# A 4-byte column of constants gets 64 bytes: every tensor behind it moves up by 32 bytes

## Chip, core and metric

One core of a Trainium2 chip runs the whole program in one launch. The metric is device time in microseconds (us), median of several executions; less is better.

## What is computed

Attention over 32 heads (4 batches, 8 heads, 576 positions of 64) with a memory term, and behind it two feed-forward layers on the 2304 x 512 result, all in fp32:

```python
a = softmax(causal(q @ k.T / 8)); local = a @ v
mem = (phi(q) @ M_prev) / (phi(q) @ z_prev)
x = (g * mem + (1 - g) * local)            # 2304 tokens x 512

h = x @ w_in                               # 512 -> 2048, layer 1
x = where(h >= 1, h, where(h <= -1, 0, (h + 1)**2 / 4)) @ w_out

h = x @ w_in2                              # layer 2
out = (max(h, 0) + alpha * min(h, 0)) @ w_out2
```

## The kernel before, in words

**Attention** (up to about 280 us of the trace) works through 16 pairs of heads in plain fp32 on TensorE, with VectorE (DVE), ScalarE (ACT) and GpSimd (POOL) around it. While it runs, twelve of the sixteen slices of layer 1's weights are already loaded and split.

**Feed-forward.** The tokens form four blocks of 512 and a short one of 256. In each layer a block passes sixteen slices f of the inner dimension. `hidden` (line 823) makes `hid` for one slice, `project` (line 877) adds the slice's share to `y`. To keep fp32's accuracy at a faster matmul format, each operand is split in a high and a low part (dtype float32r), and each product is made of three matmuls: high x high, high x low, low x high. So one slice is 4 chunks x 3 = 12 matmuls in `hidden` and again 12 in `project`, 512 columns wide (256 in the short block; in layer 2's short block `project` has 2 x 3 = 6 matmuls, still 512 wide). Each matmul has a weight load of its own, since its stationary operand is another.

Which tensor is moving and which stationary: in `hidden` x is moving and w stationary; in `project` of layer 1 g is moving and w stationary; in `project` of layer 2 w is moving and g stationary. The profile writes a matmul as out<-moving,stationary: hid<-x_hi,w_hi_late has x_hi moving and w_hi_late stationary.

`project` runs three slices behind `hidden` (`LAG`). A block is therefore: hidden for slices 0, 1, 2 and 3 without a `project` between, the two alternating up to slice 15, and at the end four `project` in a row, of slices 12 to 15. TensorE's order is written out by hand, and semaphores tie the engines together: DVE reads `hid`, makes `part` and `g_raw`; ACT makes `g_hi`; POOL makes `g_lo` (a ring of three slots).

**Where the tensors lie.** The first tensors (`keep`) live through the whole program: `xT`, `w_hi`, `w_lo` (slices 0 to 11, `EARLY`), `x_hi`, `x_lo`, `half_col`, `alpha_in`. Behind them lie the attention's tensors, and later, in the same room, the feed-forward's own: `part`, `g_raw`, `g_hi`, `g_lo`, `w_hi_late`, `w_lo_late` (slices 12 to 15), `w_stage`. Each is placed right behind the one before it in every partition, with its size rounded up to 32 bytes. `half_col` holds one value, 0.5, which ACT takes as the bias of the square in layer 1 (line 929).

Of the kernel before, what the change touches and what calls it, by code (L numbers as in the profile page):

```python
# [14 lines left out]
F32 = mybir.dt.float32  # L15
# [6 lines left out]
P = 128  # L22
# [35 lines left out]
def after(eng, sem, count):  # L58

    if not isinstance(count, int) or count > 0:  # L60
        eng.wait_ge(sem, count)


def fused_kernel(nc, q, k, v, M_prev, z_prev, beta, w1_in, w1_out, w2_in, w2_out, alpha, out):
# [10 lines left out]
    with top:  # L75
        def sem(name):
            return top.enter_context(nc.semaphore(name))

        def keep(name, shape, dt):
            return top.enter_context(nc.sbuf_tensor(name, shape, dt))  # L80
# [4 lines left out]
        w_lo = keep("w_lo", [P, EARLY, WT], F32R)  # L85
        x_hi = keep("x_hi", [P, KC, NB], F32R)
        x_lo = keep("x_lo", [P, KC, NB], F32R)
        half_col = keep("half_col", [P, 1], F32)
        alpha_in = keep("alpha_in", [P, FT], F32)

        w_raw_in = sem("w_raw_in")
# [652 lines left out]
        with ExitStack() as ctx:  # L744
# [21 lines left out]
            s_half = sem("s_half")  # L766
# [8 lines left out]
            def weights(f):  # L775
                return (w_hi[:, f], w_lo[:, f]) if f < EARLY else (w_hi_late[:, f - EARLY], w_lo_late[:, f - EARLY])
# [6 lines left out]
            def size(b):  # L783

                return SHORT if isinstance(b, int) and b == BLOCKS - 1 else NB
# [14 lines left out]
            def rest_of_x(dve, layer, b, chunks=range(KC)):  # L800

                t = size(b)
                for c in chunks:
                    dve.wait_ge(s_xhi[layer], KC * b + c + 1)
                    dve.tensor_tensor(x_lo[:, c, 0:t], xT[:, c, bass.ds(NB * b, t)],
                                      x_hi[:, c, 0:t].bitcast(F32), ALU.subtract).then_inc(s_xlo[layer], 1)
# [43 lines left out]
            def blocks_of(eng, step):  # L850

                step(0, True, False)
                with eng.Fori(1, BLOCKS - 1) as b:
                    step(b, False, False)
                step(BLOCKS - 1, False, True)
# [102 lines left out]
                    blocks_of(pool, block_of(layer))  # L958

            def feed_vector(dve):  # L960
                dve.memset(half_col[:], 0.5).then_inc(s_half, 1)
                def fill(n):

                    layer, f = FILLS[n]
                    hi, lo = weights(f)
                    dve.wait_ge(s_stage[n % 2], 32 * (n // 2 + 1))
                    if layer == 1:
                        dve.wait_ge(s_out[0], FT * (BLOCKS - 1) + f + 1)
                    dve.tensor_copy(hi, w_stage[:, n % 2, :]).then_inc(s_wfill_hi, 1)
                    dve.wait_ge(s_wfill_hi, n + 1)  # L970
                    dve.tensor_tensor(lo, w_stage[:, n % 2, :], hi.bitcast(F32), ALU.subtract)\
                       .then_inc(s_wfill, 1)

                def activate(layer, b, f):
                    n = FT * b + f
                    t = size(b)
                    h = hid[:, f % RING, 0:t]
                    dve.wait_ge(s_h[layer], n + 1)
                    after(dve, s_g[layer], n)
                    if layer == 0:  # L980

                        dve.tensor_scalar(part[:, 0:t], h, -1.0, 1.0, ALU.max, ALU.min).then_inc(s_part[0], 1)  # L982
                        dve.wait_ge(s_square[0], n + 1)
                        after(dve, s_glo[0], n - 1)
                        dve.tensor_tensor(g_raw[:, f % 2, 0:t], h, part[:, 0:t], ALU.max).then_inc(s_g[0], 1)  # L985
                    else:

                        dve.tensor_scalar(part[:, 0:t], h, 0.0, alpha_in[:, f:f + 1], ALU.min, ALU.mult)\  # L988
                           .then_inc(s_part[1], 1)
                        dve.wait_ge(s_part[1], n + 1)  # L990
                        after(dve, s_glo[1], n - 1)
                        dve.scalar_tensor_tensor(g_raw[:, f % 2, 0:t], h, 0.0, part[:, 0:t],
                                                 ALU.max, ALU.add).then_inc(s_g[1], 1)

                def block_of(layer):
                    def step(b, first, last):
                        if not first:
                            rest_of_x(dve, layer, b)
                        for f in range(FT):
                            activate(layer, b, f)  # L1000
                            if layer == 0 and first and 4 <= f < 4 + LATE:
                                fill(f - 4)
                            if layer == 0 and last and f >= 3 and f % 2 == 1:
                                fill(LATE + f // 2 - 1)
                            if layer == 1 and first and 1 <= f <= FT - SOON:
                                fill(LATE + SOON + f - 1)
                        if layer == 0 and last:
                            rest_of_x(dve, 1, 0)
                    return step

                blocks_of(dve, block_of(0))
                dve.wait_ge(s_alpha, 16)
                dve.wait_ge(s_glo[0], FT * BLOCKS)
                blocks_of(dve, block_of(1))

        with nc.Block() as block:

            @block.sync
            def _(sp):
                attend_sync(sp)  # L1020
                feed_sync(sp)

            @block.gpsimd
            def _(pool):
                attend_gpsimd(pool)
                feed_gpsimd(pool)

            @block.scalar
            def _(act):
                attend_scalar(act)  # L1030
                feed_scalar(act)

            @block.vector
            def _(dve):
                attend_vector(dve)
                feed_vector(dve)

            @block.tensor
            def _(pe):
                attend_tensor(pe)  # L1040
                feed_tensor(pe)
# [20 lines left out]
```

## Time and profile before

| | us |
|---|---|
| median of 3 runs | 1083.28 |
| lowest, highest | 1083.07, 1083.41 |
| span of the profiled execution | 1081.8 |
| TensorE busy in that span | 1063.8 |
| DVE, ACT, POOL busy | 504.5, 376.3, 295.9 |

The span runs from the first to the last instruction, and the runs' time also holds what lies around it: 1083.28 - 1081.8 = 1.5 us. Matmuls are pipelined: one lasts longer than the distance to the next, so a row's mean duration is not what one costs. The cost is the distance, and the chain of waits gives it: one of its pieces is a row of matmuls of one line, and its length divided by their number is the distance from one to the next.

### The profile page before, as it was taken

Reading aid. Unit: us, or ns where it says so; the run is one execution under the profiler, and the core shown is the slowest. Engines: PE = TensorE matmul, PEld = TensorE weight load, DVE = VectorE, ACT = ScalarE, POOL = GpSimd, SP = SyncE. Lnnn points to the kernel's source line nnn. Section 1 sums busy time; section 2 is a strip of 40 time slices with the busy share of each in tenths; the row PEclk is TensorE's granted clock in tenths of the full one; section 3 lists DMA queues with packets and bytes.
Section 4 is the critical chain, followed back from the end, with each engine's and each line's share of the span. In section 5 each row is a group of like instructions: output and inputs, shape, how many; then the busy total and the mean of one; then the engine's idle time right before and its main releaser. Section 6 shows DMA issues by size and latency. Waiting matters only on the chain.

```text
span 1081.8 us, 16242 instructions
## 1 busy us (share of the span) xinstructions
PE 1063.8 (98%) x5434; PEld 824.8 (76%) x5434; DVE 504.5 (47%) x977; ACT 376.3 (35%) x820; POOL 295.9 (27%) x230
## 2 busy tenths in 40 slices
PE   8999999999999999999999999999999999999998
PEld 5655565555788888888888899888888888888897
DVE  7788888887442322332332256752322322232232
ACT  5776676677422422332232233111211211211121
POOL 4243434431222222132222222322222122122222
PEclk9999999999999999999999999999999999999999
DMA  4333333331120000000000002310100100010010
GB/s 92 70 100 88 91 98 90 80 94 17 39 79 1 1 1 1 0 0 0 0 0 0 0 22 96 98 59 0 39 1 1 39 0 0 0 39 0 0 40 20
DMA packets 88613, 37.75 MB, mean 35 GB/s; under 512 B 63744, under 2 KB 82176, under 8 KB 88576
## 3 DMA queue, kind: packets, MB, share of 16 engines
q1 hardware_dynamic: 88576, 37.25, 12.6%
q8 instruction: 23, 0.38, 0.1%
q14 instruction: 14, 0.11, 0.0%
HBM read 32.52 MB, written 4.72 MB: 34 GB/s over the span
## 4 chain that ended last, share of the span: by engine, by line
PE 90%; DVE 4%; ACT 3%; issue 2%; SPq 0%; DMA 0%; ACTq 0%; DVEq 0%; POOL 0%
PE y L877 37%; PE hid L823 37%; PE score L626 5%; PE turn L639 4%; PE acc L658 3%; ACT prob L312 2%; DVE total_eps L480 2%; PE acc L648 1%; PE score L586 1%; DVE prob L491 1%; PE turn L586 1%; ACT prT L323 1%; PE turn L604 0%; DMA z_in<-in_z_prev 0%; DVE total_inv L485 0%
## 5 line engine op out<-in xcount | busy, mean ns | idle before, releaser
L952 POOL TENSOR_TENSOR g_lo<-g_raw,g_hi 128x512 fp32r<-128x512 f32 (+1 forms) x160 | 193.0, 1206 | 625.7 <-ACT g_hi L935 625.7
L935 ACT ACTIVATE g_hi<-g_raw 128x512 fp32r<-128x512 f32 (+1 forms) x160 | 94.3, 589 | 400.5 <-PE y L877 352.0
L823 PE MATMUL hid<-x_hi,w_hi 128*128 128x512 f32 (+1 forms) x480 | 177.6, 370 | 0.0
L823 PE MATMUL hid<-x_lo,w_hi 128*128 128x512 f32 (+1 forms) x480 | 177.5, 370 | 0.0
L823 PE MATMUL hid<-x_hi,w_lo 128*128 128x512 f32 (+1 forms) x480 | 176.7, 368 | 0.0
L988 DVE TENSOR_SCALAR part<-hid,alpha_in 128x512 f32<-128x512 f32 (+1 forms) x80 | 55.8, 697 | 246.7 <-PE hid L823 246.7
L982 DVE TENSOR_SCALAR part<-hid 128x512 f32<-128x512 f32 (+1 forms) x80 | 51.0, 637 | 191.0 <-PE hid L823 190.3
L929 ACT ACTIVATE part<-part,half_col 128x512 f32<-128x512 f32 (+1 forms) x80 | 54.5, 682 | 161.2 <-DVE part L982 160.9
L823 PEld LDWEIGHTS hid<-x_hi,w_hi 128*128 128x128 f32 x480 | 90.4, 188 | 17.0 <-ACT prob L312 0.2
L823 PEld LDWEIGHTS hid<-x_lo,w_hi 128*128 128x128 f32 x480 | 90.4, 188 | 15.9
L823 PEld LDWEIGHTS hid<-x_hi,w_lo 128*128 128x128 f32 x480 | 90.5, 189 | 15.8
L626 PE MATMUL score<-kphiT,q_diag 128*128 128x64 f32 (+7 forms) x320 | 100.5, 421 | 0.0
L312 ACT ACTIVATE prob<-score,low 128x64 f32<-128x64 f32 (+2 forms) x144 | 76.2, 531 | 58.2 <-DVE low L469 58.0
L877 PE MATMUL y<-g_hi,w_lo 128*128 128x512 f32 (+1 forms) x240 | 89.7, 374 | 0.0
L877 PE MATMUL y<-g_lo,w_hi 128*128 128x512 f32 (+1 forms) x240 | 89.7, 374 | 0.0
L877 PE MATMUL y<-g_hi,w_hi 128*128 128x512 f32 (+1 forms) x240 | 89.4, 373 | 0.0
L877 PE MATMUL y<-w_hi,g_hi 128*128 128x512 f32 x216 | 85.7, 397 | 0.0
L877 PE MATMUL y<-w_lo,g_hi 128*128 128x512 f32 x216 | 85.5, 396 | 0.0
L877 PE MATMUL y<-w_hi,g_lo 128*128 128x512 f32 x216 | 85.5, 396 | 0.0
L985 DVE TENSOR_TENSOR g_raw<-hid,part 128x512 f32<-128x512 f32 (+1 forms) x80 | 51.0, 638 | 66.2 <-ACT part L929 66.2
L491 DVE TENSOR_SCALAR prob<-prob,total_inv,rest 128x64 f32<-128x64 f32 (+2 forms) x144 | 77.1, 583 | 4.0 <-DVE total_inv L485 1.3
L469 DVE TENSOR_REDUCE low<-score 128x1 f32<-128x64 f32 (+2 forms) x144 | 67.4, 485 | 23.6 <-PE score L630 22.7
(100 smaller groups left out, 1698.7 us busy)
## 6 DMA issues: line engine op xcount, KB each, us to landing
w_stage<-in_moe_w_in SPq DMA_DIRECT2D x20, 256.0 KB, 2.7
w_stage<-in_moe_w_out SPq DMA_DIRECT2D x20, 256.0 KB, 3.0
q_in<-in_q SPq DMA_DIRECT2D x32, 128.0 KB, 2.5
k_in<-in_k SPq DMA_DIRECT2D x32, 128.0 KB, 2.4
v_in<-in_v SPq DMA_DIRECT2D x32, 128.0 KB, 2.4
out<-w_stage SPq DMA_DIRECT2D x4, 1024.0 KB, 4.2
w_raw<-in_moe_w_in SPq DMA_DIRECT2D x12, 256.0 KB, 2.7
w_raw<-in_moe_w_out SPq DMA_DIRECT2D x12, 256.0 KB, 2.9
```

The source lines that it names most:

```text
L312: act.activation(prob[:, PROB_AT[i]:PROB_AT[i] + n], score[:, at:at + n], ACT.Exp, bias=low[:, i:i + 1], scale=-1.0, accum_out=total[:, i: ...
L469: dve.tensor_reduce(low[:, i:i + 1], score[:, at:at + D * (i + 1)], AX.X, ALU.min).then_inc(s_low, 1)
L491: dve.tensor_scalar(tile, tile, total_inv[:, i:i + 1], rest2[:, bass.ds(hp, 1)], ALU.mult, ALU.mult).then_inc(s_scaled, 1)
L626: pe.matmul(score[:, at + lo:at + hi], q_diag[:, i, :], kT[:, lo:hi], start=True, stop=hi < n)
L823: mm = pe.matmul(hid[:, f % RING, 0:size(b)], wgt[:, at], x[:, c, 0:size(b)], start=c == 0 and wgt is hi and x is x_hi, stop=c == KC - 1 a ...
L877: mm = pe.matmul(dst, left, right, start=f == 0 and k == 0, stop=f == FT - 1 and k == 2)
L929: act.activation(part[:, 0:t], part[:, 0:t], ACT.Square, bias=half_col[:, 0:1], scale=0.5).then_inc(s_square[0], 1)
L935: act.activation(g_hi[:, f % G_RING, 0:t], g_raw[:, f % 2, 0:t], ACT.Copy)\
L952: pool.tensor_tensor(g_lo[:, f % G_RING, 0:t], g_raw[:, f % 2, 0:t], g_hi[:, f % G_RING, 0:t].bitcast(F32), ALU.subtract)\
L982: dve.tensor_scalar(part[:, 0:t], h, -1.0, 1.0, ALU.max, ALU.min).then_inc(s_part[0], 1)
L985: dve.tensor_tensor(g_raw[:, f % 2, 0:t], h, part[:, 0:t], ALU.max).then_inc(s_g[0], 1)
L988: dve.tensor_scalar(part[:, 0:t], h, 0.0, alpha_in[:, f:f + 1], ALU.min, ALU.mult)\
```

## The change

`half_col` gets 16 columns in place of one, and the memset that fills it is cut to its first column, so it still writes one value. ACT reads the same column as before.

```diff
@@ -85,7 +85,7 @@
-        half_col = keep("half_col", [P, 1], F32)
+        half_col = keep("half_col", [P, 16], F32)
         alpha_in = keep("alpha_in", [P, FT], F32)
@@ -958,7 +958,7 @@
-                dve.memset(half_col[:], 0.5).then_inc(s_half, 1)
+                dve.memset(half_col[:, 0:1], 0.5).then_inc(s_half, 1)
```

No instruction is added, taken away or moved on any engine. What changes is where the tensors behind `half_col` begin. Byte addresses in a partition, from the two compiled programs:

```
tensor                      before   mod 128  mod 512     after   mod 128  mod 512
w_hi (slices 0 to 11)        53376         0      128     53376         0      128
w_lo                        102528         0      128    102528         0      128
x_hi                        151680         0      128    151680         0      128
x_lo                        159872         0      128    159872         0      128
half_col                    168064         0      128    168064         0      128
alpha_in                    168096        32      160    168128        64      192
g_hi                        174304        96      224    174336         0      256
g_lo                        180448        96      224    180480         0      256
w_hi_late (slices 12 to 15) 186592        96      224    186624         0      256
w_lo_late                   202976        96      224    203008         0      256
attention: q_in, k_in, phi, v_in, m_in, z_in, ident    96, 224        ->     0, 256
attention: q_diag, kphiT, prob, prT0, prT1             96, 480        ->     0,   0
```

Within the tensors the matmuls start at multiples of 512 bytes in the feed-forward, so the last columns hold for all its operands.

## Rows read from the trace of the kernel before

**Rows 1.** The page: span, busy times, and the chain's shares.

```profile
span 1081.8 us, 16242 instructions
...
PE 1063.8 (98%) x5434; PEld 824.8 (76%) x5434; DVE 504.5 (47%) x977; ACT 376.3 (35%) x820; POOL 295.9 (27%) x230
...
PE 90%; DVE 4%; ACT 3%; issue 2%; SPq 0%; DMA 0%; ACTq 0%; DVEq 0%; POOL 0%
```

**Rows 2.** Busy time in a stretch: start:end length, PE, PEld, DVE, ACT, POOL, PEclk, DMA.

```profile
282.00:678.00 396.00, 396.00 (x1901) 330.13 (x1900) 137.64 (x200) 119.58 (x197) 95.65 (x80) 1.00 0.05 17
```

**Rows 3.** Waits, whole span: who waits for whom, us in total, times, longest.

```profile
ACT g_hi L935 <- PE y L877: 352.0, 116, 5.0
...
PE turn L639 <- DVE prob L491: 11.4, 13, 1.0
```

**Rows 4.** Matmuls by shape, 282.3 to 1078 us: count | busy us, mean ns.

```profile
L823 PE MATMUL hid<-x_hi,w_hi 128*128 128x512 f32 x376 | 147.1, 391 | 0.0
...
L877 PE MATMUL y<-w_hi,g_hi 128*128 128x512 f32 x216 | 85.7, 397 | 0.0
...
L877 PE MATMUL y<-g_hi,w_hi 128*128 128x512 f32 x192 | 76.0, 396 | 0.0
...
L823 PE MATMUL hid<-x_hi,w_hi_late 128*128 128x512 f32 x128 | 50.7, 396 | 0.0
...
L877 PE MATMUL y<-w_hi_late,g_hi 128*128 128x512 f32 x72 | 28.0, 389 | 0.0
...
L877 PE MATMUL y<-g_hi,w_hi_late 128*128 128x512 f32 x64 | 24.9, 389 | 0.0
```

**Rows 5.** The chain of waits, layer 1: start us, length us, what.

```profile
354.99 10.89 PE y L877 x48
365.88 10.92 PE hid L823 x48
376.80 2.81 PE y L877 x12
379.62 2.76 PE hid L823 x12
```

**Rows 6.** The same chain, layer 2; the last two rows are of late slices.

```profile
689.23 2.81 PE y L877 x12
692.03 2.73 PE hid L823 x12
...
747.60 2.81 PE hid L823 x12
...
756.03 10.89 PE y L877 x48
```

**Rows 7.** In order of time: a matmul, and the weight load of the next one.

```profile
747.67 0.40 PE L823 MATMUL hid<-x_lo,w_hi_late 128*128 128x512 f32 x1
747.67 0.19 PEld L823 LDWEIGHTS hid<-x_hi,w_lo_late 128*128 128x128 f32 x1
```

**Rows 8.** The chain in the short block of layer 1, 256 columns wide.

```profile
632.38 5.75 PE hid L823 x48
638.13 1.44 PE y L877 x12
...
662.56 1.42 PE hid L823 x12
```

**Rows 9.** The chain in the short block of layer 2: `project`, 512 columns wide.

```profile
1038.53 1.40 PE y L877 x6
```

**Rows 10.** One VectorE operation with its operands at different addresses, as Rows 4.

```profile
L969 DVE CAST w_hi<-w_stage 128x1024 fp32r<-128x1024 f32 x12 | 8.2, 683 | 0.0
...
L969 DVE CAST w_hi_late<-w_stage 128x1024 fp32r<-128x1024 f32 x8 | 5.5, 682 | 0.0
```

**Rows 11.** The chain in attention, the same step in two pairs of heads.

```profile
129.27 1.34 DVE total_eps L480
...
145.95 1.42 DVE total_eps L480
```

## Prediction

> **What bounds the kernel now.** I read the page first: TensorE is busy 98% of the span, and 90% of the chain that ended last is its own work [rows 1]. Then the stretches: in the feed-forward TensorE is busy in 396.00 of 396.00 us, at a granted clock of 1.00 (the 2.4 GHz level), while no other engine reaches 36% of the stretch [rows 2]. The view of waits has no wait of TensorE behind 282 us; it is ACT that waits for TensorE there, 352 us in all, and the 11.4 us that TensorE waited for a VectorE result lie in attention [rows 3]. So from 282 to 1078 us, about 796 us, the time is the number of matmuls times the distance from one to the next. Nothing but that distance can shorten it.
>
> **The distance isn't one number.** The matmuls of the feed-forward have one form, but their durations fall in two classes: 396 or 397 ns, and 389 to 391 ns [rows 4]. The chain gives the distances. In layer 1 the 48 matmuls of `project` on slices 12 to 15 take 10.89 us, 226.9 ns each, and right behind them 48 of `hidden` on slices 0 to 3 take 10.92. But 12 of `project` on an early slice take 2.81 us, 234.2 ns each [rows 5]. In layer 2 `project` on early slices has 2.81 again and on late ones 10.89 for 48, `hidden` on early slices 2.73, and on late slices 2.81 [rows 6].
>
> What divides the classes? Not the tensors alone, and not one address: `hidden` is fast on early weights and slow on late ones; `project` is slow on early ones and fast on late ones, in layer 1 with g moving and in layer 2 with g stationary. The table of addresses orders all of it. Both operands at 0 modulo 128 (hidden, early): fast. Both at 96 (project, late): fast. One at 0 and one at 96 (project early, hidden late): slow. So it is their difference that counts. It has a place to act, since each matmul streams its moving operand while the next one's stationary operand is loaded: both start at 747.67 [rows 7]. After the change the difference is 0 modulo 128 for every matmul of the feed-forward.
>
> Could it be the place and not the address? `hidden` on late slices stands at 2.81 us between the same neighbours as on early ones at 2.73 [rows 6], with the same work of the other engines around it. The Trainium skill ("TensorE: Matmul & The Clock Gate", section "Step-by-step: what each phase is for") speaks against this change: TensorE has two independent read ports, and loading the next weights takes no read bandwidth from the running matmul. By that rule operand addresses could not matter here and the time would stay at 1083.3 us; the rows just named don't bear it out.
>
> **Is 128 bytes the modulus?** The rows before can't settle it by addresses: all fast pairs are also equal modulo 512, and the slow ones become 128 apart in a raster of 256 or 512. But the distances speak for 128. At 2.4 GHz 226.9 ns are 544.6 cycles, 512 + 32. In the short block 48 matmuls of 256 columns take 5.75 us [rows 8], 119.8 ns or 287.5 cycles, 256 + 32. Both are whole multiples of 32 cycles (17 and 9), and not of 64 or 128; in 32 cycles a stream of one fp32 column per cycle passes 128 bytes. The slow distance, 562 cycles, is no such multiple. I read that as two streams that fall in step where their addresses agree in that raster, and never do where they don't.
>
> **The sum, against the profiled execution.** It is made from the matched price of 226.9 ns, so 12 matmuls are 2.72 us.
> - Slow groups of 12: in each of the 8 full blocks of the two layers 12 of `project` and 4 of `hidden`, 128 groups. The counts agree: 3 x 192, 3 x 216 less the 72 of the short block, and 3 x 128 make 1536 [rows 4]. Each gains 12 x (234.2 - 226.9) ns = 0.088 us: 11.2 us.
> - Layer 2's short block: 12 groups of 6 at 1.40 us [rows 9] against 6 x 0.2269 = 1.36: 0.5 us.
> - `hidden` on early slices in layer 1: equal operands already, but 2.76 us where they follow a slow group [rows 5]. I take it that they fall out of step at the switch and need some matmuls to find it again; with no slow group left they should be at 2.72. There are 33 of these groups (9 in the first block, 8 in the others): 1.3 us.
> - The same in layer 2, 32 groups at 2.73 [rows 6], and 7 groups of 48 at 10.92 against 10.89 [rows 5]: 0.2 + 0.2 us.
> - A loss: at 256 columns the unequal pairs cost nothing more, and those of `hidden` even less, 1.42 us for 12 against 1.44 [rows 8]. Eight groups in the two short blocks lose 0.02 each: -0.2 us.
>
> The total is 11.2 + 0.5 + 1.3 + 0.4 - 0.2 = 13.2 us. The span goes from 1081.8 to 1068.6, and with the 1.5 us around it the time is 1070.1 us.
>
> **What else moves.** The memset writes as much as before. In attention all operands of TensorE shift together, so every difference among them stays. Other engines read and write 32 bytes further on. VectorE's cast takes 683 ns from 96 to 0 and 682 ns from 96 to 96 [rows 10]; for ACT, POOL and the DMAs I know of no such pair, and in the feed-forward they are covered by TensorE, with ACT idle for up to 5.0 us at a time [rows 3]. In attention they are on the path. I take 0 there, and as the bound both ways the difference that one step of the chain shows between two pairs of heads anyway, 1.42 - 1.34 = 0.08 us [rows 11], times 16 pairs: 1.3 us. When TensorE gets faster, a slice of both steps falls from 5.57 to 5.45 us; ACT's idle time of up to 5.0 us shrinks by 0.1, and nothing there becomes late.
>
> **Rivals.**
> - *Switches cost.* The 0.04 us extra of [rows 5] comes from the switch between the lines and not from unequal addresses. Then every group of 12 ends at 2.76: 128 groups gain 0.05 (6.4 us), and layer 2's 32 early ones lose 0.03 (1.0). Time: 1083.3 - 5.4 = 1077.9 us. For it: the groups behind a switch are the longer ones. Against it: layer 2 has switches too, and 2.73. Chance 0.08.
> - *The raster is coarser.* Address bits 7 and 8 count, so the 1608 unequal matmuls stay unequal, now 128 bytes apart in 512 where they were 96 apart. With the price unchanged the time stays 1083.3. For it: no row has a pair equal modulo 128 and unequal modulo 512 in this format. Against it: the multiples of 32 cycles. This is also the case in which the change doesn't do what it says. Chance 0.07.
> - *Addresses don't act.* The two streams don't meet at all, and the classes come from something else that differs between early and late slices. Time: 1083.3 us. Against it: the class turns around between `hidden` and `project`, which no property of early or late slices alone would do [rows 5, 6]. Chance 0.02. (It is the skill's rule of the independent ports, named above.)
> - *The wrong step.* The raster is coarser, and the new offset does find a step, but one later: 18 x 32 = 576 cycles, 240.0 ns. The 1608 matmuls then cost 240.0 - 234.2 = 5.8 ns more, 9.3 us: 1092.6 us, slower than before. It decides as soon as the distance of these lies above 234.2 ns. For it: the offset of 128 is new. Against it: both kinds of equal pair that the trace has, at 0 and at 96, stand at 17 steps and not at 18. Chance 0.04.
>
> **How the numbers follow.** The forecast of 1070.1 us has the remaining 0.79. Its own range, with attention's 1.3 us both ways, is 1068.8 to 1071.4; if the early groups of layer 1 keep their 2.76, the upper end is 1072.7. About 0.04 of its chance lies outside that. To reach 8 in 10 the range is taken up to the first rival, with its price: 1068.5 to 1078. That holds 0.75 + 0.08 = 0.83. By 0.2% (2.2 us), about what a measurement of this kernel can tell from no change: faster is the forecast and the first rival, 0.87; the same 0.09; slower 0.04.
>
> **What would show it.** In the profile after: `project` on early and `hidden` on late slices at 2.72 us for 12, in both layers, and mean durations of 389 to 391 ns in all rows of [rows 4]; `hidden` on early slices of layer 1 at 2.72 and not 2.76; the short blocks at 1.44 throughout; attention's end within 1.3 us of where it is. If the slow groups stay at 2.81 or go above, 128 isn't the modulus. If they reach 2.76 and stop there, the switches cost. If attention moves by more than 1.3 us, another engine's addresses matter, and the sum is wrong for a reason that I gave no price.

## Result: 2.3 us faster, not 13

The changed kernel takes 1081.05 us (median of 13, 1080.66 to 1081.42), the kernel before 1083.35 in the same runs: ratio 0.9977, 95% interval [0.9969, 0.9985]. The forecast was 1070.1 with a range of 1068.5 to 1078. The direction came out, the size didn't: a sixth of the 13.2 us.

The page of the changed kernel; TensorE is the bound as before [rows 1]:

```profile
span 1079.1 us, 16242 instructions
...
PE 1060.2 (98%) x5434; PEld 823.7 (76%) x5434; DVE 504.1 (47%) x977; ACT 376.0 (35%) x820; POOL 295.4 (27%) x230
```

Its matmuls by shape, as in [rows 4]: the rows that should have fallen to 389 to 391 ns fell by one or two.

```profile
L877 PE MATMUL y<-w_hi,g_hi 128*128 128x512 f32 x216 | 85.3, 395 | 0.0
...
L823 PE MATMUL hid<-x_hi,w_hi_late 128*128 128x512 f32 x128 | 50.6, 395 | 0.0
```

The chain of waits in layer 1 (start us, length us, what), the answer to [rows 5]:

```profile
354.25 10.90 PE y L877 x48
365.15 10.88 PE hid L823 x48
376.04 2.79 PE y L877 x12
378.83 2.73 PE hid L823 x12
```

and in layer 2, the answer to [rows 6]:

```profile
686.88 2.80 PE y L877 x12
689.68 2.76 PE hid L823 x12
...
745.26 2.79 PE hid L823 x12
...
753.62 10.94 PE y L877 x48
```

`project` on early slices stands at 2.79 and 2.80 where it had 2.81 and where 2.72 was forecast. `hidden` on late slices stands at 2.79 in layer 2 and at 2.80 in layer 1. `hidden` on early slices has changed places: 2.73 in layer 1, where it had 2.76, and 2.76 in layer 2, where it had 2.73. The short blocks moved by 0.01 us a group:

```profile
1035.99 1.39 PE y L877 x6
```

**Where the 2.3 us come from.** The feed-forward's dense part runs from the 24 `hidden` matmuls behind attention's last step to the piece behind the last matmul. In the chain of the kernel before that is

```profile
282.31 0.89 PE hid L823 x3
...
1077.96 0.02 issue
```

and of the changed one

```profile
282.01 1.13 PE hid L823 x4
...
1075.38 0.02 issue
```

Both views end at 283 us and so show only the first few of the 24 matmuls. The part takes 795.65 us before and 793.37 after: 2.28 us less, the whole gain of the medians. (The two spans differ by 2.7; the other 0.3 lies in attention, 282.31 against 282.01, and an experiment below asks whether it is real.) By the groups: layer 1 gains some 0.9 us on its 48 early `project` groups (2.81 to 2.79) and 0.7 on its 32 early `hidden` groups (2.76 to 2.73 or 2.74); layer 2 gains about 0.8 on 48 early `project` groups and 0.3 on 16 late `hidden` ones (2.81 to 2.79), and loses 0.8 on 32 early `hidden` groups (2.73 to 2.76). Layer 1's 16 late `hidden` groups gain hardly 0.1. They stand at 2.80 now, and before the change half of them stood at 2.79 already:

```profile
335.37 2.79 PE hid L823 x12
...
340.97 2.81 PE hid L823 x12
```

The unequal matmuls are still unequal, only 128 bytes apart and not 96.

### The profile page after: what moved, and what is told of

Same layout as the page of the kernel before. It is cut to its first block, busy times and chain, and to the rows that moved or that the text cites. A ratio compares the mean times of both kernels' runs of the same rounds, so it can differ in the third digit from the quotient of the medians.

```text
span 1079.1 us, 16242 instructions
## 1 busy us (share of the span) xinstructions
PE 1060.2 (98%) x5434; PEld 823.7 (76%) x5434; DVE 504.1 (47%) x977; ACT 376.0 (35%) x820; POOL 295.4 (27%) x230
## 4 chain that ended last, share of the span: by engine, by line
PE 90%; DVE 4%; ACT 3%; issue 2%; SPq 0%; DMA 0%; ACTq 0%; DVEq 0%; POOL 0%
PE y L877 37%; PE hid L823 37%; PE score L626 5%; PE turn L639 4%; PE acc L658 3%; ACT prob L312 2%; DVE total_eps L480 2%; PE acc L648 1%; PE score L586 1%; DVE prob L491 1%; PE turn L586 1%; ACT prT L323 1%; PE turn L604 0%; DMA z_in<-in_z_prev 0%; DVE total_inv L485 0%
## 5 line engine op out<-in xcount | busy, mean ns | idle before, releaser
L988 DVE TENSOR_SCALAR part<-hid,alpha_in 128x512 f32<-128x512 f32 (+1 forms) x80 | 55.8, 697 | 246.3 <-PE hid L823 246.3
```

## Experiments

Four theories stood against each other. **Theory A**: the coarser raster; address bits above the seventh count, so 128 bytes apart is still unequal. **Theory B**: addresses don't act, the classes belong to places in the program. **Theory C**: equality modulo 128 is enough, but a switch between tensors costs. Later **Theory D**: only one common address for everything works.

### All equal modulo 512, and 256 apart

Two kernels that only widen the column further:

```diff
-        half_col = keep("half_col", [P, 16], F32)
+        half_col = keep("half_col", [P, 112], F32)     # e1_equal512
+        half_col = keep("half_col", [P, 48], F32)      # e2_equal256
```

> The column gets 112 words in place of 16, so every tensor behind it lies 384 bytes further on than after the change, and all operands of the feed-forward are equal modulo 512 (128). Theory A, the coarser raster (bits 7 or 8 of the address count): every group of 12 comes to 2.72 us, and the time falls by the 11.2 us that the trace after the change still has above 226.7 ns a matmul: about 1070. Theory B, addresses don't act and the classes belong to the places in the program: groups stay at 2.79 to 2.81, time 1081 to 1083. Theory C, only 128 bytes count but a switch between tensors costs: as after the change, 1081.

> The column gets 48 words: operands that differed stay 256 bytes apart modulo 512, equal modulo 256. Theory A with a raster of 256 bytes: all groups at 2.72, about 1070. Theory A with a raster of 512: still unequal, groups of 12 between 2.75 and 2.85, time 1076 to 1090. Theories B and C: 1081.

Measured: 1069.71 us with equality modulo 512, ratio 0.9876 [0.9859, 0.9892]; 1069.75 us with the operands 256 bytes apart, ratio 0.9876 [0.9859, 0.9892]. The chain of the second, layer 1:

```profile
352.83 10.88 PE y L877 x48
363.71 10.88 PE hid L823 x48
374.59 2.72 PE y L877 x12
377.31 2.72 PE hid L823 x12
```

Every group of 12 in the full blocks is at 2.72. So operands equal modulo 256 bytes are enough, equality modulo 128 is not, and B and C fall. The gain against the kernel before, 1083.15 in these runs, is 13.4 us, where the prediction's sum for "all equal" had 13.2. Layer 2's short block is not where that sum had it:

```profile
1055.86 1.39 PE y L877 x6
```

Its `project` groups go from 1.40 to 1.39, and not to 1.36.

### The price of every distance, by itself

A kernel of nothing but matmuls, the stationary operand d bytes behind the moving one, one source line for each d:

```python
for j in range(48): mm = pe.matmul(ps[:, j % 4, 0:512],
    sta[:, d // 4 + 128 * (j % 12):d // 4 + 128 + 128 * (j % 12)], mov[:, 0:512], start=True, stop=True)
```

> Nothing is left of the computation but zeros in the output: rows of 48 matmuls of 512 columns in the feed-forward's format on zeros, each with its own weight load, moving operand at a fixed address, the stationary one d bytes further on, d from 0 to 480 in steps of 32, then 0, 4, 8, 16, 512, 1024, 96, 0; every d has a line of its own. Theory A: 48 take 10.9 us at d = 0, 512 and 1024, and more in between; a raster of 256 gives 10.9 at 256 as well, one of 128 also at 128 and 384. d = 96 gives 11.24, d = 128 gives 11.19, as in the two kernels. Theory B: 10.9 for all d.

The chain, from line 38 (d = 0) in steps of 32 bytes a line to line 46 (d = 256):

```profile
28.46 10.89 PE ps L38 x48
39.34 11.19 PE ps L39 x48
50.54 11.20 PE ps L40 x48
61.74 11.24 PE ps L41 x48
72.97 11.16 PE ps L42 x48
84.13 11.20 PE ps L43 x48
95.33 10.99 PE ps L44 x48
106.33 11.20 PE ps L45 x48
117.52 10.89 PE ps L46 x48
```

Per matmul that is 226.9 ns at 0 and 256, 234.2 at 96 (line 41), 232.5 at 128 (line 42), 229.0 at 192. From 288 to 480 the seven values from 32 to 224 repeat, each within 0.01 us. d = 128 had been expected at 11.19. So the row gives the size of the change's effect, apart from what happens at the switches: from 96 to 128 bytes a group of 12 saves 12 x 1.7 ns = 0.02 us, and from 96 to 256 it saves 12 x 7.3 ns = 0.09. In `project` of layer 1 the sign is turned, g moves and lies behind w: before it was -96, that is 160 (11.20, 2.80 for 12, where the kernel has 2.81), after it -128, that is 128.

### Each group is priced by its own pair

The kernel before, with room put in front of two groups of the feed-forward's tensors:

```diff
+            pad = sb("pad", [P, 40])            # 160 bytes
             part = sb("part", [P, NB])
...
+            pad_late = sb("pad_late", [P, 24])  # 96 bytes more
             w_hi_late = sb("w_hi_late", [P, FT - EARLY, WT], F32R)
```

> The kernel before, but among the feed-forward's own tensors g_hi and g_lo are moved by 160 bytes, to the same address modulo 256 as the early weights and x, and the late weights by 256, so that they stay 96 bytes from x and are now 96 from g too. Theory A (raster of 256, each matmul priced by its own pair): project on early slices falls to 2.72 us for 12; hidden on late slices stays at 2.81; project on late slices, fast before, gets slow, 48 in 11.24 us in layer 1 and 11.20 in layer 2. From the 1069.7 us with all equal: 32 groups of 12 x 0.09 and 8 of 48 x 0.33 and 0.2 for the short block, 1075.4. Theory D, only one common address for all works and an unequal pair spoils its neighbours: the equal groups stay near 2.80, about 1083.

Measured: 1075.64 us (1075.46 to 1075.90), ratio 0.9927 [0.9910, 0.9943]. Its chain, late slices of layer 1:

```profile
345.28 2.81 PE hid L825 x12
348.09 2.73 PE y L879 x12
350.82 2.81 PE hid L825 x12
353.63 11.24 PE y L879 x48
```

and of layer 2:

```profile
750.64 11.20 PE y L879 x48
```

Slow and fast groups stand side by side as their own addresses say, 11.24 and 11.20 are the row's prices for 96 and 160, and 1075.4 was expected. Theory D falls. An equal group behind an unequal one costs 2.73 in place of 2.72 here: the switch's price is small. Why it is 0.04 in [rows 5] and 0.01 here stays open. Nor do these groups of one kind each tell whether a matmul's moving operand counts against its own stationary operand or against the next one's, which is loaded beside it [rows 7].

### Feed-forward alone, attention alone

```diff
+            pad = sb("pad", [P, 8])             # e3_ff_only32, in the kernel before
+            pad = sb("pad", [P, 40])            # e5_ff_only160, in the kernel before
+            pad = sb("pad", [P, 56])            # e6_attention_only, in the changed kernel
             part = sb("part", [P, NB])
```

> The kernel before with the shift of 32 bytes in the feed-forward's own tensors alone; attention's tensors lie where they did. If the gain of 2.3 us is TensorE's distance in the feed-forward, the time is that of the change, 1081.0 to 1081.4, with the groups of 12 as after it (2.79 early, layer 1); if attention has a part in it, up to 0.3 us of the gain is missing (the trace after the change enters the feed-forward 0.3 us earlier).

> The kernel before with 160 bytes in front of the feed-forward's own tensors and nothing else: they are then equal to x and the early weights modulo 256, and attention's tensors lie as before. Theory A, with attention taking no part: 1069.7, as with all operands equal by the wider column, all groups of 12 at 2.72. If attention's shift took part in the gain of those kernels, the time is higher by that part.

> The changed kernel with 224 bytes in front of the feed-forward's own tensors: they lie 256 bytes behind where they lay before the change, the same modulo 256, while attention's tensors keep the change's shift of 32. If attention has no part in the 2.3 us, the time is that of the kernel before, 1083.3. In the single profiles TensorE enters the feed-forward at 272.3 to 272.5 us where attention is shifted (three kernels) and at 272.8 to 273.4 where it isn't (four): if that is an effect of the addresses and not of the run, the time is 0.3 to 0.7 lower, 1082.6 to 1083.0. The feed-forward itself takes 795.3 us from its 25th matmul to its last, as before the change.

| kernel | us | before in the same runs | ratio, 95% interval | feed-forward in the chain |
|---|---|---|---|---|
| the change | 1081.05 | 1083.35 | 0.9977 [0.9969, 0.9985] | 793.37 |
| e3, feed-forward + 32 | 1080.90 | 1083.15 | 0.9979 [0.9969, 0.9988] | 793.37 |
| e6, attention + 32 | 1083.49 | 1083.48 | 0.9998 [0.9989, 1.0007] | 795.66 |
| e5, feed-forward + 160 | 1070.51 | 1083.63 | 0.9878 [0.9862, 0.9895] | 782.27 |
| e2, column of 48 words | 1069.75 | 1083.15 | 0.9876 [0.9859, 0.9892] | 782.28 |

The 32 bytes in the feed-forward are the whole effect, and attention's shift by 32 bytes is worth nothing that can be measured. The single profiles had hinted at more: TensorE enters the feed-forward between 281.85 and 282.88 us, but that is the execution and not the layout, as e6 shows. Its chain has attention shifted and enters latest but one; that execution took 1084.10 us, the longest of its kernel's eleven:

```profile
281.75 1.08 PE acc L658 x12
282.84 0.43 PE hid L824
```

The feed-forward itself repeats to 0.01 us from kernel to kernel of the same layout modulo 256. e5 came out at 1070.51 where 1069.7 was expected. Its feed-forward is e2's to 0.01 us, so what is more lies outside it. The kernel before was 0.5 us slower in e5's runs too, so of the 0.8 us 0.3 remain (a gain of 13.1 against 13.4); whether attention's shift by 160 bytes in e1 and e2 is worth them, or chance, these runs don't tell. Of the kernels that compute everything, e1, e2 and e5 are the fastest here, each faster than both the kernel before and the changed one.

### Other widths, other formats

> Again rows of matmuls on zeros and nothing of the computation. (1) 512 columns: stationary behind by 4, 8 and 16 bytes (d = 252, 248, 240) and d = 200, 184: all above 10.9 us for 48 if only equality gives the fast step. (2) Both operands moved by 96 or by 128: 10.88, since only the difference counts; the moving one alone by 96 is d = -96, that is 160: 11.20; by 352 the same; by 128 11.16. (3) Widths 128, 256, 384, 448 at d = 0: width + 32 cycles, 3.20, 5.76, 8.32, 9.60 us for 48. (4) Stationary operand with 64 and 32 columns at d = 0. If the 32 extra cycles are one per 16 bytes that the weight load reads (32 such pieces in 128 words): 512 + 16 and 512 + 8 cycles, 10.56 and 10.40 us. If they are a fixed cost of a switch or a step of the clock: 10.88 in both. (5) Plain fp32 and bf16 at d = 0, 32, 64, 96, 128, 192, 256: if the collision is between any two streams, both depend on d with a raster of 256 bytes, bf16 least, as its load reads half the bytes; if it needs fp32 words at one column per cycle, plain fp32, which takes 431 ns for 512 columns in attention, shows no dependence.

Rows of its chain. Lines 53 and 55: moving operand alone by 96 bytes, both by 96. Lines 58, 61, 62, 67, 69: widths 128 (d = 0), 256 (d = 0 and 96), 448 (d = 0 and 128). Lines 70 and 71: a stationary operand of 64 columns, d = 0 and 96. Line 73: one of 32 columns, d = 0.

```profile
99.08 11.20 PE ps L53 x48
...
121.47 10.91 PE ps L55 x48
...
154.44 5.31 PE ps L58 x48
...
170.47 5.80 PE ps L61 x48
176.27 5.64 PE ps L62 x48
...
212.75 9.91 PE ps L67 x48
...
232.57 9.80 PE ps L69 x48
242.37 11.04 PE ps L70 x48
253.41 10.92 PE ps L71 x48
...
275.34 11.11 PE ps L73 x48
```

Part (1) missed at one offset: d = 252 takes 10.89 us and not more than 10.9, while 248, 240, 200 and 184 take 11.20, 10.96, 11.08 and 11.14. Unequal addresses can be as fast as equal ones, as the steps of 4 bytes below show further. Part (2) came within 0.03 us of what was expected: only the difference counts. Part (3) didn't come as expected. 448 columns at d = 0 take 9.91 us, 206.5 ns or 495.5 cycles, 448 + 48 and not 448 + 32; 128 columns take 5.31, far above 3.20. Nor is d = 0 best at every width: 256 columns are faster at 96 (117.5 ns against 120.8), 448 at 128. Part (4) fell altogether: at d = 0 a narrower weight load makes the matmul slower, 230.0 and 231.5 ns against 226.9, not faster. At d = 96 it is the other way round, 227.5 ns with 64 columns (line 71) against 234.2 with 128. So the extra time is no simple count of what the load reads.

Part (5), plain fp32 on line 78 (d = 32) and bf16 on lines 84 (d = 0) and 86 (d = 32). The bf16 lines issue 96 matmuls each. The fp32 lines issue 48, and the profile records each as two:

```profile
360.69 41.20 PE ps L78 x96
...
607.89 20.72 PE ps L84 x96
...
649.33 20.72 PE ps L86 x96
```

All seven d of fp32 have 41.20 and all seven of bf16 20.72: no dependence at all. fp32 takes 429.2 ns a record and so 858.3 ns a matmul of 512 columns; bf16 takes 215.8.

The Trainium skill ("TensorE: Matmul & The Clock Gate", section "Back-to-back issue gap") gives N / 2.4 + 2.5 ns for the isolated gap between two matmuls, which is bf16's 215.8 here. The same section of the Trainium skill puts a stream of weight loads and matmuls, as this one is, at about 131 ns for 512 columns; the row doesn't agree with that, and it decides. The Trainium skill's rule that the two read ports are independent ("TensorE: Matmul & The Clock Gate", section "Step-by-step: what each phase is for") agrees with the rows of fp32 and bf16. The float32r rows of the second experiment, where the distance changes with the operands' offset alone, don't agree with it, and they decide.

### Steps of 4 bytes

> Rows of 48 matmuls on zeros, nothing of the computation: the stationary operand d bytes behind the moving one, d from 0 to 252 in steps of 4, a line each. The two runs of rows so far have 10.88 at 0 and 252, 11.0 at 240 and 192, 11.08 at 200 and 8, and 11.1 to 11.24 else. If equal addresses are the best there is, no d stands below 10.88; if the collision has a pattern within a row of 16 bytes, d = 4 k and d + 16 differ in a regular way; a d below 10.85 would be a better layout than all equal.

Its chain, d = 4 x (line - 38). Lines 39, 48, 68, 71 and 101 are d = 4, 40, 120, 132 and 252:

```profile
39.93 11.16 PE ps L39 x48
...
140.40 11.20 PE ps L48 x48
...
363.81 10.89 PE ps L68 x48
...
397.02 10.94 PE ps L71 x48
...
731.18 10.89 PE ps L101 x48
```

No d stands below 10.89, so equal addresses are the floor at 512 columns. But they aren't alone on it: 120, 144, 156, 228 and 252 have 10.89 as well, 132 and 240 come near (10.94, 10.96), and the rest take 11.01 (at 192) to 11.37 (at 164). No regular pattern with 16 bytes is to be seen. d = 4 already costs 232.5 ns a matmul, as much as 128.

## Why the prediction was right and wrong

**Right: where the time is.** TensorE's distance in the feed-forward bounds the kernel, nothing else came late, and the whole gain lies there.

**Right: what makes the classes.** The difference between the two operands' addresses sets the distance at 512 columns. It was read from the rows of before alone, by laying the address table beside [rows 5] and [rows 6], and the row of distances shows it by itself.

**Wrong: the step "Is 128 bytes the modulus?"** It argued that 226.9 and 119.8 ns are 17 and 9 times 32 cycles, that a stream passes 128 bytes in 32 cycles, and that the raster is therefore 128. The raster is 256 bytes: d = 128 costs 11.16 us for 48, d = 256 costs 10.89. The reasoning had two points to stand on, and both widths were multiples of 32 themselves, with the same 32 on top. The next width shows how little that was: 448 columns take 495.5 cycles, which is not a multiple of 32. A pattern in durations was taken for evidence on addresses. The text itself said that no row had a pair equal modulo 128 and unequal modulo 512, and then gave that case a chance of 0.07, and 0.04 to its variant with a later step.

**Right in kind, wrong in size: the rival "The raster is coarser".** It is what happened. Its price was left unchanged, 1083.3 us, with 96 bytes standing for all unequal distances. 128 bytes cost 232.5 ns and not 234.2, by the row of distances. On the 1608 matmuls that would be 2.7 us; the early `hidden` groups of layer 1 gain 0.7 and those of layer 2 lose about as much, and the feed-forward ends at 2.28. Two pieces of the size of the 0.4 between stand in the chain: the late `hidden` groups of layer 1 gain 0.1 and not 0.3, since half of them stood at 2.79 before, and the late `project` groups of layer 2 lose 0.2 (10.94 against 10.89, four times). Smaller ones remain both ways. The rival "The wrong step" (240.0 ns) didn't occur in any row, the highest is 11.37 us for 48 or 236.9 ns.

**The sum.** Its terms, 11.2 + 0.5 + 1.3 + 0.4 - 0.2 = 13.2 us, nearly add up for the layout that they really describe: with all operands equal modulo 256 the kernel gains 13.4 us. That it comes so near is partly luck. The second term, 0.5 us for layer 2's short block, comes to 0.1, since its groups of 6 stay at 1.39 with equal operands. The first comes to about 11.4 (120 groups from 2.81 to 2.72, and 8 that stood at 2.79), the fourth to some 0.6, and they make up for it. The third counts 33 groups where there are 32, which leaves its 1.3 us, and it holds: with no slow group left the early `hidden` groups stand at 2.72. The reading "out of step behind a slow group" fits that, but no run shows the step itself. The rival "Switches cost" falls. Only the premise that the change makes that layout was false.

**Attention at 0 within 1.3 us** came out: ratio 0.9998 with attention alone shifted by the change's 32 bytes.

**The range** was too narrow by what it left out. The modulus had one argument behind it that was not an address argument, and the case beside it ends at 1081 to 1083. A range that took it in as seriously as the evidence deserved would have reached to 1083.

## What to carry to other kernels

In float32r matmuls of 512 columns with a weight load each, place the moving and the stationary operand at the same address modulo 256 bytes: here that is 226.9 against up to 234.2 ns a matmul, 13.1 us or 1.2% of this kernel for 160 bytes of padding (e5). At 256 and at 448 columns another offset was faster, and with plain fp32 and bf16 at 512 columns none of seven offsets made a difference. When a modulus is in question, list the pairs that agree in one candidate and differ in the next: if the trace has none, price the case from a row of its own, or measure the distances one by one in a kernel of nothing but matmuls, which takes a single run.

## What the hardware showed that I had not expected

- The distance depends on the operands' offset modulo 256 bytes, down to single words: 226.9 ns at d = 0, 232.5 at d = 4, 234.2 at 96, 229.0 at 192, 236.9 at the worst d. A few other d share the floor.
- Of the three formats tried only float32r shows it. Plain fp32 (2 x 429.2 ns) and bf16 (215.8 ns) are flat over all seven d.
- A narrower stationary operand is slower at d = 0: 64 columns 230.0, 32 columns 231.5 ns. At d = 96 one of 64 columns is faster than one of 128, 227.5 against 234.2.
- float32r at 128 columns takes 110.6 ns, twice bf16's 55.8 (5.36 us for 96), and only 10 ns less than at 256 columns (120.8). So at 128 it is not its columns that set the time; what does is not shown.
- What happens between the two streams is open. The runs fix the price of each offset and rule out a plain count of words read; they don't show the mechanism.
